# Attention and two MLPs on one core: the last four key blocks of three tiles multiplied as unsplit fp32

### What does this kernel compute?

```python
# q, k, v: (2, 8, 1152, 64); x: (1152, 512); w_in: (512, 2048); w_out: (2048, 512)
q_pool = q.reshape(B, H, S // 2, 2, D).mean(axis=3)
scores = np.matmul(q_pool, k.transpose(0, 1, 3, 2)) / np.sqrt(D)
scores = scores - np.max(scores, axis=-1, keepdims=True)
attn = np.exp(scores)
attn = attn / (np.sum(attn, axis=-1, keepdims=True) + 1e-09)
x = np.matmul(attn, v)                 # to (1152, 512)
h = x @ w_in;  x = np.maximum(0.01 * h, h) @ w_out
h = x @ w_in2; x = (h * np.tanh(softplus(h))) @ w_out2
```

### What was edited?

For tiles 3, 4 and 5 of each pair, the second fill (key blocks 5 to 8) is no longer split. ScalarE copies it whole, as fp32, into `pT_raw`, and VectorE's low rest of that fill is left out. In the two 192-column groups of a pair, which use just these tiles, the eight fp32r products of these key blocks become four fp32 products, with 64 weight columns from `v_end`, a copy of the values' last four blocks that comes by a DMA of its own for each head. The groups then have 14 products instead of 18, and their shares per step are 8 and 6, and 7 and 7. `v_cat` has three slots in place of four. The addition of 1e-9 to the row sum goes from VectorE to GpSimd.

```diff
-        v_cat = sb(attn, "v_cat", [P, 4, KT, 2, D], F32R)
+        v_cat = sb(attn, "v_cat", [P, 3, KT, 2, D], F32R)
+        v_end = sb(attn, "v_end", [P, 3, 4, D])
...
+        pT_raw = sb(attn, "pT_raw", [P, 4, 3 * P])
...
+        def is_raw(fill):
+            return fill % 2 == 1 and fill // 2 % PT in (3, 4, 5)
...
-        VALUES = {6: (0, 0, 9, 0), 7: (0, 9, 18, 0), 8: (1, 0, 10, 0), 0: (1, 10, 18, 1), 1: (2, 0, 9, 1),
-                  2: (2, 9, 18, 1), 3: (3, 0, 8, 1), 4: (3, 8, 10, 1), 5: (3, 10, 18, 1)}
+        VALUES = {6: (0, 0, 9, 0), 7: (0, 9, 18, 0), 8: (1, 0, 8, 0), 0: (1, 8, 14, 1), 1: (2, 0, 7, 1),
+                  2: (2, 7, 14, 1), 3: (3, 0, 8, 1), 4: (3, 8, 10, 1), 5: (3, 10, 18, 1)}
...
+            def load_v_end(head):
+                if head >= 3:
+                    sp.wait_ge(pv_done, 2 * (head - 3) + 2)
+                sp.dma_start(v_end[:, head % 3, :, :], v[head, :, KT - 4:KT, :]).then_inc(v_end_in[head % 3], 16)
...
+            def guard_sum(tile):          # on GpSimd, behind normalise(step - 2) of each step
+                s = slice(tile % NS, tile % NS + 1)
+                pool.wait_ge(exp_done, tile + 1)
+                pool.tensor_scalar(rowsum[:, s], rowsum[:, s], 1.0, 1e-9, ALU.mult, ALU.add).then_inc(sum_guarded, 1)
...
-                act.copy(fill_at(pT_hi, fill), fill_from(fill)).then_inc(hi_done, 1)
+                act.copy(raw_at(fill) if is_raw(fill) else fill_at(pT_hi, fill), fill_from(fill)).then_inc(hi_done, 1)
...
-            def guard_sum(tile):
-                s = slice(tile % NS, tile % NS + 1)
-                dve.wait_ge(exp_done, tile + 1)
-                dve.tensor_scalar(rowsum[:, s], rowsum[:, s], 1e-9, None, ALU.add).then_inc(sum_guarded, 1)
...
-                for fill in fills[:1]:
-                    lo_of_fill(fill)
-                if 0 <= step - 1 < TILES:
-                    guard_sum(step - 1)
-                for fill in fills[1:2]:
-                    lo_of_fill(fill)
+                for fill in fills:
+                    if not is_raw(fill):
+                        lo_of_fill(fill)
...
-                if fill >= 2:
-                    pe.wait_ge(lo_done, fill - 1)
+                if fill >= 2 and is_raw(fill - 2):
+                    pe.wait_ge(hi_done, fill - 1)
+                elif fill >= 2:
+                    pe.wait_ge(lo_done, splits(fill - 2))
...
+                middle = g % 4 in (1, 2)
...
+                products = [(kt, part) for kt in range(5 if middle else KT) for part in range(2)]
+                if middle:
+                    products[8:8] = [(kt, None) for kt in range(5, KT)]
...
+                    if part is None:
+                        c = (g % 4 - 1) * width
+                        last = pe.matmul(ps[0:D, 7, 0:width], v_end[:, head % 3, kt - 5, :], pT_raw[:, kt - 5, c:c + width],
+                                         start=first, stop=final)
```

More of the change, by code:

```diff
@@ L102, in attention_two_mlps @@
         k_in, q_in, v_in = sem("k_in"), sem("q_in"), [sem("v_in0"), sem("v_in1")]
+        v_end_in = [sem(f"v_end_in{j}") for j in range(3)]
         k_twice = [sem(f"k_twice{j}") for j in range(4)]
@@ L131, in fills_at, with splits @@
             return [2 * tile, 2 * tile + 1]
+        def is_raw(fill):
+            return fill % 2 == 1 and fill // 2 % PT in (3, 4, 5)
+        def splits(fill):
+            return sum(not is_raw(f) for f in range(fill + 1))
         def keys_of(fill):
@@ L141, in fill_at, with raw_at @@
             return pT[:, first:first + n, c:c + P].rearrange("p t (h n) -> p h t n", h=2)
+        def raw_at(fill):
+            c = (fill // 2 % PT - 3) * P
+            return pT_raw[:, :, c:c + P].rearrange("p t (h n) -> p h t n", h=2)
         def fill_banks(fill):
@@ L160, in groups_over, with products_of @@
             return 4 * pair + [1, 1, 1, 2, 3, 3, 4, 4, 4][t]
-        VALUES = {6: (0, 0, 9, 0), 7: (0, 9, 18, 0), 8: (1, 0, 10, 0), 0: (1, 10, 18, 1), 1: (2, 0, 9, 1),
-                  2: (2, 9, 18, 1), 3: (3, 0, 8, 1), 4: (3, 8, 10, 1), 5: (3, 10, 18, 1)}
+        def products_of(g):
+            return (18, 14, 14, 18)[g % 4]
+        VALUES = {6: (0, 0, 9, 0), 7: (0, 9, 18, 0), 8: (1, 0, 8, 0), 0: (1, 8, 14, 1), 1: (2, 0, 7, 1),
+                  2: (2, 7, 14, 1), 3: (3, 0, 8, 1), 4: (3, 8, 10, 1), 5: (3, 10, 18, 1)}
         def values_at(step):
@@ L178, in group_ended @@
             made = values_at(step) if step >= 0 else None
-            return made[0] if made and made[2] == 2 * KT else None
+            return made[0] if made and made[2] == products_of(made[0]) else None
         STEPS = TILES + 6
@@ L260, in _ @@
             load_v(2)
+            for head in range(3):
+                load_v_end(head)
             for u in range(NR):
@@ L266, in _ @@
                     load_v(2 * n + 3)
+                if n >= 1:
+                    load_v_end(2 * n + 1)
+                if n + 1 < NPAIR:
                     move_k(n + 1, 1)
                     move_q(n + 1)
+                    if n >= 1:
+                        load_v_end(2 * n + 2)
                 if n + 2 < NPAIR:
@@ L339, in hi_of_v @@
                 pool.wait_ge(v_in[head % 2], 16 * (head // 2 + 1))
-                if head >= 4:
-                    pool.wait_ge(pv_done, 2 * (head - 4) + 2)
-                pool.tensor_scalar(v_cat[:, head % 4, :, 0, :], v_raw[:, head % 2, :, :], 1.0, 1.0, ALU.mult, ALU.mult)\
+                if head >= 3:
+                    pool.wait_ge(pv_done, 2 * (head - 3) + 2)
+                pool.tensor_scalar(v_cat[:, head % 3, :, 0, :], v_raw[:, head % 2, :, :], 1.0, 1.0, ALU.mult, ALU.mult)\
                     .then_inc(v_split, 1)
@@ L346, in lo_of_v @@
                 pool.wait_ge(v_split, 2 * head + 1)
-                pool.tensor_tensor(v_cat[:, head % 4, :, 1, :], v_raw[:, head % 2, :, :],
-                                   v_cat[:, head % 4, :, 0, :].bitcast(F32), ALU.subtract).then_inc(v_split, 1)
+                pool.tensor_tensor(v_cat[:, head % 3, :, 1, :], v_raw[:, head % 2, :, :],
+                                   v_cat[:, head % 3, :, 0, :].bitcast(F32), ALU.subtract).then_inc(v_split, 1)
             def normalise(tile):
@@ L377, in _ @@
                     normalise(step - 2)
+                if 0 <= step - 1 < TILES:
+                    guard_sum(step - 1)
                 more = n + 1 < NPAIR
@@ L739, in values @@
                 head = 2 * pair + hh
+                middle = g % 4 in (1, 2)
                 if a == 0:
-                    last_tile = PT * pair + (2, 4, 5, 8)[g % 4]
+                    last_fill = 2 * (PT * pair + (2, 4, 5, 8)[g % 4]) + 1
                     pe.wait_ge(v_split, 2 * head + 2)
-                    pe.wait_ge(lo_done, 2 * last_tile + 2)
+                    pe.wait_ge(lo_done, splits(last_fill))
+                    if middle:
+                        pe.wait_ge(hi_done, last_fill + 1)
+                        pe.wait_ge(v_end_in[head % 3], 16 * (head // 3 + 1))
                     if g:
                         pe.wait_ge(x_added, g)
+                products = [(kt, part) for kt in range(5 if middle else KT) for part in range(2)]
+                if middle:
+                    products[8:8] = [(kt, None) for kt in range(5, KT)]
+                assert len(products) == products_of(g)
                 for i in range(a, b):
[L747 to L750, removed]
+                    kt, part = products[i]
+                    first, final = i == 0, i == len(products) - 1
+                    if part is None:
+                        c = (g % 4 - 1) * width
+                        last = pe.matmul(ps[0:D, 7, 0:width], v_end[:, head % 3, kt - 5, :], pT_raw[:, kt - 5, c:c + width],
+                                         start=first, stop=final)
+                    else:
+                        last = pe.matmul(ps[:, 7, 0:width], v_cat[:, head % 3, kt, :, :].rearrange("p a d -> p (a d)"),
+                                         (pT_hi, pT_lo)[part][:, kt, col:col + width], start=first, stop=final)
+                if b == len(products):
                     last.then_inc(pv_done, 1)
@@ L760, in up @@
                 if u == 3:
-                    pe.wait_ge(lo_done, FILLS)
+                    pe.wait_ge(lo_done, splits(FILLS - 1))
                 if u == NF:
```

### What does the profiler show before the change?

One profiled execution on the slowest core, in us unless ns is written; L12 is line 12 of the kernel. 1 busy time (PEld: TensorE's weight loads), 2 busy tenths in 40 slices (PEclk: granted clock), 3 DMA queues, 4 the chain that ended last, 5 costly groups with the idle time before them and its releaser, 6 DMA issues.

```text
span 675.6 us, 12136 instructions
## 1 busy us (share of the span) xinstructions
PE 644.4 (95%) x4656; PEld 614.8 (91%) x4656; DVE 495.9 (73%) x966; ACT 359.1 (53%) x627; POOL 278.1 (41%) x227
## 2 busy tenths in 40 slices
PE   2799999999999998999999999999899999999997
PEld 2698988988898888899999999999899999999996
DVE  3798998998898983783343346446988888888886
ACT  3687887878797785431211122334654454445443
POOL 3878878787887557990000004765300000000000
PEclk9999999999999999999999999999999999999999
DMA  8656574535645003450000001332000010001001
GB/s 244 199 159 143 140 177 115 167 91 157 135 139 133 1 1 125 162 182 32 0 1 1 1 0 64 125 125 93 1 1 1 0 48 1 2 0 48 1 1 47
DMA packets 17626, 51.77 MB, mean 77 GB/s; under 512 B 2208, under 2 KB 3744, under 8 KB 17568
## 3 DMA queue, kind: packets, MB, share of 16 engines
q1 hardware_dynamic: 17568, 51.00, 26.3%
HBM read 32.11 MB, written 2.36 MB: 51 GB/s over the span
## 4 chain that ended last, share of the span: by engine, by line
PE 84%; DVE 6%; DMA 4%; POOL 2%; ACT 1%; issue 1%; SPq 1%; ACTq 0%; DVEq 0%
PE ps L775 28%; PE ps L802 28%; PE ps L720 12%; PE ps L748 11%; PE ps L733 5%; DVE prob L566 3%; DMA q_st<-q_raw 2%; DMA q_raw<-in_q_dram 1%; DMA w_raw<-in_w_dram 1%; SPq L253 1%; DVE numer L634 1%; POOL w_st L367 0%; POOL q_raw L322 0%; POOL prob L353 0%; DVE pT_lo L571 0%
## 5 line engine op out<-in xcount | busy, mean ns | idle before, releaser
L802 PE MATMUL ps<-g_hi,w_st 128*128 128x384 f32 x768 | 211.3, 335 | 7.4 <-DVE x_lo L662 2.8
L775 PE MATMUL ps<-x_hi,w_st 128*128 128x384 f32 x768 | 212.8, 338 | 0.0
L802 PEld LDWEIGHTS ps<-g_hi,w_st 128*128 128x128 f32 x768 | 140.2, 188 | 9.3 <-DVE g_lo L623 3.2
L367 POOL TENSOR_TENSOR w_st<-w_raw,w_st 128x512 fp32r<-128x512 f32 x64 | 89.7, 1430 | 135.9 <-ACT w_st L455 135.9
L775 PEld LDWEIGHTS ps<-x_hi,w_st 128*128 128x128 f32 x768 | 140.5, 188 | 0.0
L775 PE MATMUL ps<-x_lo,w_st 128*128 128x384 f32 x384 | 129.9, 338 | 0.0
L802 PE MATMUL ps<-g_lo,w_st 128*128 128x384 f32 x384 | 128.6, 335 | 0.0
L720 PE MATMUL ps<-k_st,q_st 128*128 128x384 f32 x480 | 101.4, 350 | 18.5 <-DVE q_st L551 9.5
L566 DVE TENSOR_SCALAR_CACHE_REDUCE prob<-ps 128x1152 f32<-128x1152 f32 x72 | 97.6, 1356 | 23.1 <-PE ps L720 22.3
L353 POOL TENSOR_SCALAR prob<-prob,recip 128x1152 f32<-128x1152 f32 x72 | 88.8, 1233 | 53.1 <-DVE recip L582 52.7
L571 DVE TENSOR_TENSOR pT_lo<-ps,pT_hi 128x640 fp32r<-128x640 f32 (+1 forms) x144 | 106.3, 750 | 2.6 <-ACT pT_hi L433 2.0
(11 more groups left out here) (54 smaller groups left out, 698.1 us busy)
## 6 DMA issues: line engine op xcount, KB each, us to landing
w_raw<-in_w_dram SPq DMA_DIRECT2D x32, 512.0 KB, 3.2
q_st<-q_raw SPq DMA_DIRECT2D x28, 288.0 KB, 4.4
v_raw<-in_v_dram SPq DMA_DIRECT2D x16, 288.0 KB, 4.8
q_raw<-in_q_dram SPq DMA_DIRECT2D x7, 576.0 KB, 4.6
k_raw<-in_k_dram SPq DMA_DIRECT2D x7, 576.0 KB, 6.3
k_st<-k_hi SPq DMA_DIRECT2D x14, 288.0 KB, 3.2
k_st<-k_raw SPq DMA_DIRECT2D x14, 288.0 KB, 3.9
out_dram<-y_out SPq DMA_DIRECT2D x12, 192.0 KB, 2.2
```

Of the source, the lines that this page charges most:

```text
L367: pool.tensor_tensor(w_slot(1, u % NF, c.start, c.stop), w_raw[:, u % NR, c], w_slot(0, u % NF, c.start, c.stop).bitcast(F32), ALU.subtract)\
L775: last = pe.matmul(up_bank(u), w_slot(a, ft, kt * P, kt * P + P), (x_hi, x_lo)[b][:, kt, tokens(bk)], start=(kt == 0 and n == 0), stop=(kt ...
L802: last = pe.matmul(down_bank(dt), w_slot(a, ft, DM + dt * P, DM + dt * P + P), (g_hi, g_lo)[b][:, u % NG, :], start=(ft == 0 and n == 0), ...
```

### How long did it take before?

| | before |
|---|---|
| median of three executions | 680.97 us |
| profiled execution: its own time | 677.4 us |
| profiled execution: span | 675.6 us |
| PE busy | 644.4 us (95%) |
| DVE busy | 495.9 us (73%) |
| ACT busy | 359.1 us (53%) |
| POOL busy | 278.1 us (41%) |
| L720 scores: idle of PE before them, in the whole span | 18.5 us, of it 9.5 us for the first `q_st` |
| granted TensorE clock | 1.00 |

### What did the forecast say?

The prediction took TensorE to bound attention, with VectorE close behind. To 681 us it added 8 for the fp32 products and took off 1.5 for VectorE's relief, giving about 687.5 us, between 683 and 693.

### Faster or slower?

New time over old: 1.0162, so slower.

| | before | after |
|---|---|---|
| median | 681.22 us (4 runs, 680.58 to 681.58) | 692.42 us (4 runs, 689.30 to 694.89) |
| ratio of after to before | | 1.0162, 95% interval 1.0126 to 1.0199 |
| profiled execution: its own time, span | 677.4 us, 675.6 us | 693.06 us, 691.2 us |
| PE busy | 644.4 us | 659.5 us |
| DVE busy | 495.9 us | 469.1 us |

The change made the kernel 11.2 us slower. In the two profiled executions, 11.9 us of the difference in span arise before the first product of the MLPs, so in attention.

A forecast was written before the change was run, and what follows sets the result against it.

The forecast's parts named there:

- TensorE is the limit, and VectorE's work is hidden behind it: In attention: TensorE busy 39.8 of 40 us, VectorE 37.0; nearly all of the 27 us taken from VectorE is hidden.
- the relief of VectorE: In attention, taking work off VectorE gives back 4 us at most, 1 to 2 expected, 1.5 in the sum.
- The price of an fp32 product: On TensorE in attention: four streams of 192 columns, 0.32 to 0.44 us each; net loss 6 to 14 us, about 8.
- GpSimd's addition ... cost nothing: In attention, the addition and extra value loads lie off TensorE's path and cost nothing if the next pair's query split isn't late.
- the split of these queries isn't late: Condition in attention: GpSimd's addition and the extra value loads cost nothing if the next pair's query split isn't late.
- 72 additions of 143 ns: On VectorE in attention: 10 us taken away, beside 16 us for 24 low rests of 680 ns.
- The strongest case for the other side: In attention: fp32 streams twice, 14 us cancel, VectorE's relief saves 3 us, time 678 us; chance 0.08 of over 0.2% faster.
- The extra loads of the values: In attention: they have room off TensorE's path and cost nothing if the next pair's query split isn't late.

### Why was the prediction right in direction and range, and 4.9 us short?

The kernel is 11.2 us slower (692.42 us after 681.22) mainly because the 64 unsplit fp32 products hold TensorE about 10 us longer than the 128 fp32r products that they replace, and TensorE is what attention waits for; the addition moved to GpSimd adds about 2 us. With each fp32 product turned into one fp32r product, and everything else of the change left in place, the kernel took 678.95 us, 13.5 us less. With the fp32 products kept and only the addition put back on VectorE it took 688.46 us, still 1.08% over the kernel before (0.86% to 1.30%).

**TensorE is the limit, and VectorE's work is hidden behind it: right.** The prediction gave the relief of VectorE 1 to 2 us. With VectorE relieved of the 24 low rests alone, the kernel took 679.81 us beside 681.30, a gain whose interval reaches to zero (ratio 0.9964 to 1.0005), and the nine steps of the fourth pair kept their 29.37 us. After the change VectorE was busy 469.1 us in place of 495.9, and attention still ended 11.9 us later in the profiled execution.

**The price of an fp32 product: right in size, a little small.** The prediction took an fp32 product of 192 columns to stream them four times, 0.32 to 0.44 us, and put the loss at about 8 us. The trace after has four of them in 1.45 us, 0.36 us each, against 0.22 us for the two fp32r products replaced: 64 x 0.14 = 9 us. What the sum did not have is the change of type: in the step where fp32r products stand on both sides, distances of 0.29 and 0.20 us in place of 0.19 and 0.11 make about 0.2 us more in each pair. By the lengths of the steps the products cost 1.26 us a pair, so 10 us.

The Trainium skill (FP8 and Floating Point Precision, TensorE Precision Notes) gives true FP32 four passes through the array. The trace agrees in size: fp32r products of 384 columns start 0.17 us apart, so 192 columns come to about 0.09 us, and 0.36 us is four times that. The trace doesn't show the passes themselves. It records each fp32 product as two weight loads of 0.14 us and two matmuls, and whether the columns or the weight loads set the 0.36 us was not tried; that part of the prediction's reasoning stays open.

**"GpSimd's addition ... cost nothing": this step failed.** The prediction looked at the path of the next pair's queries and at the mean load of GpSimd, and not at who waits for the addition. Its condition, that the split of these queries isn't late, held: TensorE waited 0.6 us for them in the profile after and 1.2 before. But VectorE's reciprocal waits for the addition, and the next row maximum stands in VectorE's queue behind that reciprocal. At the start of the kernel GpSimd is splitting the second pair's keys and has no gap, so the reciprocal waited 1.62 and 1.54 us, and the first pair took 34.4 us in place of 31.9. The addition moved alone made the kernel before 0.33% slower (0.09% to 0.58%), 2.2 us by the means and 0.4 us by the medians, and its first pair 1.6 us longer. Put back alone in the changed kernel it gave 4.0 us by the medians, but about 2 us where only runs with a mean clock of 1.00 are compared, and made the first pair 2.8 us shorter. So it accounts for about 2 of the 11.2 us, and by the length of the first pair for no more than 2.8.

**What VectorE got for it was overstated.** The prediction counted 72 additions of 143 ns as 10 us taken from VectorE. Where one stood between two low rests, the next operation started 0.06 us after its start (25.29 to 25.35 us in the profile before), since the records overlap; on GpSimd the same addition takes 0.27 us from its start to the next start (19.89 to 20.16 us in the profile after).

Of the 4.9 us by which the forecast was short, the price of the products makes about 2 (10 us in place of 8) and the addition about 2; the relief of VectorE, put at 1.5 us and measured with an interval that reaches to zero, can be the rest.

The strongest case for the other side was an fp32 product that streams its columns only twice and so costs 0.22 us; the measured 0.36 us excludes that price.

The extra loads of the values and the three slots were predicted to cost nothing. They stayed in the kernel that took 678.95 us, so they can't carry the loss. A cost of a few microseconds would not have been seen there: that kernel came out 4 us above what the products alone would give, which is put down to VectorE becoming the limit, and that was argued from its timeline, not tried.

### What carries over to other kernels?

Where one engine has no idle time, first price the change on that engine, in distances from start to start: two cheap products may be less than one exact one, however much the exact one saves elsewhere. A small operation moved to an idle engine isn't free if a busy engine waits for its result: it takes its place in the other queue, and one must look where that queue stands when the result is wanted, at the start of the kernel above all. And what a relieved engine gains should be counted by the start of its next operation, since short records overlap.

### What did the runs show of the hardware?

A matmul of two fp32 operands, 128 rows by 64 weight columns and 192 moving columns, is recorded as two weight loads and two matmuls and takes 0.36 us from start to start; an fp32r product of the same moving width with 128 weight columns takes 0.11 us.

The granted clock isn't 1.00 throughout in all executions. In the profile after, it fell to half (1.2 GHz) for 3.4 us twice, in the MLPs, each time as TensorE came out of a wait. Windows of the first stretch (busy us and xcount of PE, PEld, DVE, ACT and POOL, then the granted clock, DMA share and GB/s) and its PE timeline:

```profile
289.00:291.00 2.00, 1.47 (x9) 1.15 (x7) 1.33 (x3) 1.89 (x4) 1.75 (x2) 1.00 0.71 258
291.00:293.00 2.00, 0.65 (x2) 0.65 (x3) 1.97 (x3) 1.44 (x2) 2.00 (x2) 0.89 0.07 20
293.00:295.00 2.00, 2.00 (x8) 2.00 (x8) 1.97 (x2) 0.00 (x0) 2.00 (x3) 0.50 0.66 246
```

```profile
292.35 0.53 PE L848 MATMUL ps<-g_hi,w_st 128*128 128x384 f32 x1 [1.88 <-DVE g_lo L652]
292.68 0.52 PE L848 MATMUL ps<-g_lo,w_st 128*128 128x384 f32 x1
293.00 0.84 PE L848 MATMUL ps<-g_hi,w_st 128*128 128x384 f32 x2
293.64 0.52 PE L848 MATMUL ps<-g_lo,w_st 128*128 128x384 f32 x1
```

After an idle time of 1.88 us the products start 0.32 us apart, where they are 0.17 us apart at full clock (287.85 to 288.02 us in the same profile). The second stretch follows an idle time of 2.85 us. The kernel before has such stretches in most executions too: of its 25 later runs three had a mean clock of 1.00 and took 676.75 to 679.38 us, and the rest were at 0.995 to 0.997. The four runs with the addition back on VectorE all had 1.00. So their distance of 7.2 us by the medians is about 10 us at equal clock, 687.14 to 689.43 beside 676.75 to 679.38 us, which is what the lengths of the steps give; for the whole change it is about 12 us (689.30 and 691.79 us). Why one kernel's executions meet these stretches and another's don't was not tried.
